# The product of two weights in plain fp32, spread from the first scores to the first block, and two PSUM banks for the group outputs

## The diff under test

- `w34` is multiplied in plain fp32: one matmul in place of three, on the operands as they come from memory. The splitting of `w3T` and `wout` on ScalarE and VectorE is gone, and each of the 8 tiles of `w3T` has its own place.
- The 32 quarters are spread over slots 0 to 22, with one ahead of slot 0. A slot's first quarter stands between scores and transposes, its second one behind the transposes.
- Three large loads stand ahead of the small ones that the first scores wait for.
- For odd groups up to 19 the output goes to bank U, which the first block uses later; the product with v waits for the addition of two groups ago.
- The first five of the eight `w1`, `w2` tiles are split in slots 13 to 21 (before: 21 to 25), the others in 25, 27 and 29.

```diff
-    W_SLOT, W_END, B_SLOT = 2, 22, 23
+    B_SLOT = 23
     def w34_pieces(s):
-        return range((s - W_SLOT) * 8 // 5, (s - W_SLOT + 1) * 8 // 5) if W_SLOT <= s < W_END else range(0)
+        if s < 0:
+            return range(1)
+        return range(1 + s * 31 // B_SLOT, 1 + (s + 1) * 31 // B_SLOT) if s < B_SLOT else range(0)
...
-    W12_SLOT = (21, 22, 23, 24, 25, 26, 28, 29)
+    W12_SLOT = (13, 15, 17, 19, 21, 25, 27, 29)
...
+        def o_bank(s):
+            return U if s % 2 == 1 and s < B_SLOT - 3 else O
+        def o_free(s):
+            return evacs_to(s - 2 if s < B_SLOT - 2 else s - 1)
...
             load_qk(0)
+            load_w3(0)
+            load_wout(0)
             load_qk(1)
             load_v(0)
-            sp.wait_ge(parted, 2)
+            load_wout(1)
             for h in range(2):
                 sp.wait_ge(padded, 3 * h + 1)
                 for part in range(2):
+                    sp.wait_ge(parted, part + 1)
                     sp.dma_start(kb[64 + part:65 + part, h, :].bitcast(F32),
...
-                load_w3(h)
+                load_wout(2 + h)
+            load_w3(1)
...
# TensorE, probs_v
-                if s >= 1:
-                    pe.wait_ge(x_ready, evacs_to(s - 1))
+                if s >= 2:
+                    pe.wait_ge(x_ready, o_free(s))
...
# TensorE, w34_piece
                 if quarter == 0:
-                    pe.wait_ge(w3T_lo, n + 1)
+                    pe.wait_ge(w3_in[n], 16)
...
                 for fb in range(2 * quarter, 2 * quarter + 2):
-                    if n == 0:
-                        pe.wait_ge(wout_lo, fb + 1)
-                    for x, (a, b) in enumerate(PASSES):
-                        mm = pe.matmul(ps[:, Y + n % 2, :], w3T[n % 4][:, a, fb, :], wout[:, fb, b, :],
-                                       start=(fb == 0 and x == 0), stop=(fb == FT - 1 and x == 2))
+                    if n == 0 and fb % 2 == 0:
+                        pe.wait_ge(wout_in[fb // 2], 16)
+                    mm = pe.matmul(ps[:, Y + n % 2, :], w3T[n][:, fb, :], wout[:, fb, :],
+                                   start=(fb == 0), stop=(fb == FT - 1))
...
# TensorE, up_b
+                    if n == 0:
+                        pe.wait_ge(x_ready, evacs_to(B_SLOT - 4))
...
# TensorE, order of a slot
+            for w in w34_pieces(-1):
+                w34_piece(w)
             for s in range(SLOTS):
                 if s < GROUPS:
                     scores(s)
                 early, late = halves(b_pieces(s))
-                for w in w34_pieces(s):
+                first, second = halves(w34_pieces(s))
+                for w in first:
                     w34_piece(w)
                 for m in early:
                     b_piece(m)
                 if 1 <= s <= GROUPS:
                     probs_transpose(s - 1)
+                for w in second:
+                    w34_piece(w)
...
# ScalarE and VectorE, weights(s): the splits of wout and w3T are gone
-                for i in range(2 * s, 2 * s + 2) if s < 4 else ():
-                    wout_hi_part(i)
-                if s in (0, 2, 4, 6):
-                    w3T_hi_part(s // 2)
                 for n in w34_ends(s - 1):
                     w34_hi_part(n)
-                for n in w34_ends(s - 2):
-                    if n + 4 < FT:
-                        w3T_hi_part(n + 4)
```

More of the change, by code:

```diff
@@ L131, in fused_kernel @@
         LATE = place[0]
-        xs, XS_PLACE = at("xs", [P, 2, 2, KT, CB], F32R)
+        xs, _ = at("xs", [P, 2, 2, KT, CB], F32R)
         us, _ = at("us", [P, 2, 2, CB], F32R)
@@ L144, in fused_kernel @@
         probs, _ = at("probs", [P, 2, 896], F32)
-        pT, PT_AT = at("pT", [P, 2, 2, 1024], F32R)
+        pT, _ = at("pT", [P, 2, 2, 1024], F32R)
         assert place[0] <= nc.sbuf_usable_end, place[0]
-        cum, _ = at("cum", [HEADS, 4, S], F32, PT_AT)
-        cum_parts, _ = at("cum_parts", [HEADS, 2, S], F32R, PT_AT + 4 * 4 * S)
+        cum, _ = at("cum", [HEADS, 4, S], F32, W_AT)
+        cum_parts, _ = at("cum_parts", [HEADS, 2, S], F32R, W_AT + 4 * 4 * S)
         TILE_B = 2 * 2 * KT * P * 4
@@ L154, in fused_kernel @@
         w_raw = [at(f"w_raw{t}", [P, 2 * KT * P], F32, W_AT + t * TILE_B + HALF_B)[0] for t in range(FT2)]
[L157 to L163, removed]
+        w3T = [at(f"w3T{i}", [P, FT, P], F32, W_AT + 2 * TILE_B + i * HALF_B)[0] for i in range(FT)]
+        wout, _ = at("wout", [P, FT, DM], F32, W_AT + 6 * TILE_B)
         w34, _ = at("w34", [P, FT, 2, DM], F32R, W_AT + FT * TILE_B)
@@ L198, in fused_kernel @@
         o_ps, o_copied, x_part, x_ready = sem("o_ps"), sem("o_copied"), sem("x_part"), sem("x_ready")
[L200 to L203, removed]
+        wout_in = [sem(f"wout_in{i}") for i in range(4)]
+        w3_in = [sem(f"w3_in{i}") for i in range(FT)]
         w34_ps, w34_hi, w34_lo = sem("w34_ps"), sem("w34_hi"), sem("w34_lo")
@@ L273, in load_w3, with load_wout @@
             def load_w3(n):
-                if n >= 4:
-                    sp.wait_ge(w34_ps, n - 3)
-                sp.dma_start(w3_raw[n % 4][:, :], w3t[n]).then_inc(w3_in[n % 4], 16)
+                sp.dma_start(w3T[n][:, :, :].rearrange("p f n -> p (f n)"), w3t[n]).then_inc(w3_in[n], 16)
+            def load_wout(i):
+                sp.dma_start(wout[:, 2 * i:2 * i + 2, :],
+                             w_out[2 * i * P:(2 * i + 2) * P, :].rearrange("(i p) n -> p i n", p=P)).then_inc(wout_in[i], 16)
             def load_w12(t):
@@ L290, in _ @@
                 for part in range(2):
+                    sp.wait_ge(parted, part + 1)
                     sp.dma_start(kb[64 + part:65 + part, h, :].bitcast(F32),
                                  cum_parts[h:h + 1, part, :].bitcast(F32)).then_inc(cum_in[h], 16)
-                sp.dma_start(wout_raw[:, 4 * h:4 * h + 4, LO, :],
-                             w_out[h * DM:(h + 1) * DM, :].rearrange("(i p) n -> p i n", p=P)).then_inc(wout_in[h], 16)
-                load_w3(h)
+                load_wout(2 + h)
+            load_w3(1)
             sp.dma_start(cum_dram.rearrange("h a s -> h (a s)"),
@@ L304, in _ @@
                     load_v(p + 1)
-                if s in (0, 1):
+                if s < FT - 2:
                     load_w3(s + 2)
@@ L308, in _ @@
                     sp.dma_start(g_col[:, :], g).then_inc(g_in, 16)
-                if s in (4, 5):
-                    load_w12(s - 4)
+                if s in (9, 10):
+                    sp.wait_ge(cum_saved, 16)
+                    for h in range(2):
+                        sp.wait_ge(cum_in[h], 32)
+                    load_w12(s - 9)
                 if grp == 2 and p + 1 < PAIRS:
@@ L314, in _ @@
                     load_cum(2 * p + 2)
-                for n in w34_ends(s):
-                    if n + 4 < FT:
[L317 to L321, removed]
+                if s in (12, 17, 22):
+                    sp.wait_ge(w34_ps, {12: 4, 17: 6, 22: FT}[s])
+                    for t in {12: (2, 3), 17: (4,), 22: (5, 6, 7)}[s]:
                         load_w12(t)
@@ L495, in probs_v @@
                             c0 = kt * P + 64 * side
-                            mm = pe.matmul(ps[:, O, side * P:(side + 1) * P].rearrange("p (a n) -> p a n", a=2),
+                            mm = pe.matmul(ps[:, o_bank(s), side * P:(side + 1) * P].rearrange("p (a n) -> p a n", a=2),
                                            vv[:, p % 2, kt, side * P:(side + 1) * P], flat[:, :, c0:c0 + 64],
@@ L505, in probs_v @@
                     for part in (HI, LO):
-                        mm = pe.matmul(ps[:, O, c0:256], vv[:, p % 2, kt, side * P:(side + 1) * P],
+                        mm = pe.matmul(ps[:, o_bank(s), c0:256], vv[:, p % 2, kt, side * P:(side + 1) * P],
                                        flat[:, part, kt * 256 + c0:kt * 256 + 256],
@@ L672, in copy_o @@
                     act.activation(act_T[64 * side:64 * side + 64, p % BATCH_PAIRS, tok:tok + n],
[L673 to L682, removed]
+                                   ps[64 - 64 * side:128 - 64 * side, o_bank(s), c0:c0 + n], ACT.Copy).then_inc(o_copied, 1)
             def w34_hi_part(n):
@@ L705, in xs_hi @@
                 act.wait_ge(x_ready, evacs_to(batches_for(c)))
-                if c == 0:
-                    act.wait_ge(w34_ps, FT)
                 if c >= 2:
@@ L786, in _ @@
                     b_piece(m)
[L787 to L791, removed]
                 if 1 <= s <= GROUPS:
@@ L795, in _ @@
                     head_q(1)
-                if s < B_SLOT:
+                if s <= B_SLOT:
                     weights(s)
@@ L902, in add_o @@
                     c0 = P * side if grp == 2 else 0
-                    ins = dve.tensor_tensor(x, ps[rows, O, c0:c0 + n], x, ALU.add)
+                    ins = dve.tensor_tensor(x, ps[rows, o_bank(s), c0:c0 + n], x, ALU.add)
                     ins.then_inc(x_part if grp == 2 else x_ready, 1)
@@ L909, in add_o @@
```

(4 more changed lines are left out.)

## What the kernel has to compute

```python
# q, k, v: [4, 8, 576, 64]; f: [4, 8, 576]
scores = scale * np.matmul(q, k.transpose(0, 1, 3, 2))
cum = np.cumsum(np.log(np.clip(f, 0.0001, 1.0)), axis=-1)
scores = np.where(causal, -1e9, scores + cum[..., :, None] - cum[..., None, :])
attn = softmax(scores)
x = np.matmul(attn, v)                        # -> [2304, 512]
h = (x @ w1) * (x @ w2) @ w3                  # w1, w2: 512 x 1024; w3: 1024 x 1024
x = h @ w_out                                 # w_out: 1024 x 512
xn = x / np.sqrt(np.mean(x * x, axis=-1, keepdims=True) + 1e-6) * rms_g
out = silu(xn @ w_gate) * (xn @ w_val) @ w_out2    # 512 x 1536, 1536 x 512
```

## Where the time went without the edit

| | before |
|---|---|
| time, median of 3 runs | 1028.44 us (1028.11 to 1029.95) |
| the profiled execution: time, span | 1028.72 us, 1026.8 us |
| granted TensorE clock, mean | 0.995 |
| TensorE (PE) busy | 988.6 us, 96% |
| VectorE (DVE) busy | 498.7 us, 49% |
| ScalarE (ACT) busy | 429.0 us, 42% |
| GpSimd (POOL) busy | 242.7 us, 24% |

### One profiled run, no edit

How to read it: one execution, slowest core, us unless ns; L and a number is a source line. 1 busy time by engine, 2 the same in 40 slices (tenths; PEclk the granted TensorE clock), 3 DMA queues, 4 the chain that set the end, 5 groups by cost and what they waited for, 6 DMA issues and landing times.

```text
span 1026.8 us, 17335 instructions
## 1 busy us (share of the span) xinstructions
PE 988.6 (96%) x6506; PEld 937.8 (91%) x6506; DVE 498.7 (49%) x1220; ACT 429.0 (42%) x1025; POOL 242.7 (24%) x326
## 2 busy tenths in 40 slices
PE   3889889999999999999999999999999999999998
PEld 2777789999999999999999999999999999999997
DVE  7877777667676766754566643211212212112111
ACT  4765657556555656643344442211312212112111
POOL 6455635554454444417100000000000000000000
PEclk9999989999999999999999999999999999999999
DMA  7423321111111121003002310100100100100001
GB/s 279 148 94 119 132 72 48 64 63 60 34 58 64 63 63 63 1 21 94 11 15 89 103 42 1 32 1 1 31 0 0 31 0 0 31 0 17 14 0 31
DMA packets 23787, 51.06 MB, mean 50 GB/s; under 512 B 2092, under 2 KB 11308, under 8 KB 23720
## 3 DMA queue, kind: packets, MB, share of 16 engines
q1 hardware_dynamic: 23720, 50.19, 14.6%
HBM read 45.30 MB, written 4.87 MB: 49 GB/s over the span
## 4 chain that ended last, share of the span: by engine, by line
PE 90%; DVE 4%; ACT 3%; issue 2%; DMA 1%; SPq 0%; DVEq 0%; ACTq 0%
PE ps L601 29%; PE ps L539 19%; PE ps L611 15%; PE ps L554 9%; PE ps L480 4%; PE ps L506 3%; PE ps L466 3%; PE ps L521 3%; PE ps L458 2%; PE ps L496 2%; DVE probs L874 1%; ACT pT L662 1%; ACT probs L652 1%; ACT wtile L702 1%; DMA wout_raw<-w_out 1%
## 5 line engine op out<-in xcount | busy, mean ns | idle before, releaser
L601 PE MATMUL ps<-xc,wtile 128*128 128x384 f32 x1728 | 311.1, 336 | 0.0
L601 PEld LDWEIGHTS ps<-xc,wtile 128*128 128x128 f32 x1728 | 301.6, 188 | 5.1
L539 PE MATMUL ps<-xs,wtile 128*128 128x256 f32 x1728 | 230.9, 287 | 4.3 <-DVE xs L946 3.5
L539 PEld LDWEIGHTS ps<-xs,wtile 128*128 128x128 f32 x1728 | 216.5, 192 | 6.1 <-DVE wtile L940 3.7
L1068 DVE TENSOR_TENSOR prod_c<-ps,prod_c 128x384 f32<-128x384 f32 x72 | 40.2, 558 | 293.3 <-PE ps L601 293.3
L611 PE MATMUL ps<-wod,uc 128*128 128x512 f32 x648 | 160.6, 393 | 0.0
L611 PEld LDWEIGHTS ps<-wod,uc 128*128 128x128 f32 x648 | 120.5, 188 | 23.5 <-DVE uc L1071 1.3
L386 POOL TENSOR_SCALAR probs<-probs,row_inv 128x128 f32<-128x128 f32 (+2 forms) x144 | 81.9, 580 | 220.7 <-DVE row_inv L884 220.6
L652 ACT ACTIVATE probs<-probs,row_min 128x128 f32<-128x128 f32 (+2 forms) x144 | 84.1, 585 | 87.1 <-DVE row_min L874 86.1
L554 PE MATMUL ps<-us,w 128*128 128x256 f32 x864 | 116.0, 283 | 0.4 <-DVE us L1000 0.4
L818 ACT ACTIVATE prod_c<-ps 128x384 f32<-128x384 f32 x72 | 35.4, 492 | 180.4 <-PE ps L601 180.4
(11 more groups left out here) (84 smaller groups left out, 1070.6 us busy)
## 6 DMA issues: line engine op xcount, KB each, us to landing
qk_raw<-qk SPq DMA_DIRECT2D x32, 608.0 KB, 3.9
w_raw<-w_gv SPq DMA_DIRECT2D x12, 512.0 KB, 3.5
v_raw<-v_l SPq DMA_DIRECT2D x16, 320.0 KB, 4.3
out<-act_T SPq DMA_DIRECT2D x18, 256.0 KB, 2.7
w_raw<-w3t SPq DMA_DIRECT2D x8, 512.0 KB, 5.0
w_raw<-w SPq DMA_DIRECT2D x8, 512.0 KB, 5.4
wo_raw<-wo SPq DMA_DIRECT2D x12, 256.0 KB, 2.6
wout_raw<-w_out SPq DMA_DIRECT2D x2, 1024.0 KB, 6.8
```

The lines of the kernel that those rows point to most:

```text
L539: mm = pe.matmul(ps[:, up_bank(n), j * CB:(j + 1) * CB], up_w(t, a, j, kt), xs[:, c % 2, b, kt, :], start=(kt == 0 and x == 0), stop=(kt = ...
L601: mm = pe.matmul(ps[:, slot + j, 0:CC], up_w(t, a, j, kt), xc[:, b, kt, :], start=(kt == 0 and x == 0), stop=(kt == KT - 1 and x == 2))
```

## A guess before measuring

Until the first block at 130.52 us TensorE waits in short pieces for VectorE and ScalarE, then is nearly full. Slots 2 to 22 save 9 us, the block 2: 11, taken as 10.5, giving 1018 us, range 1010 to 1026.

## On the chip

New time over old: 0.9827, so faster.

| | before | after |
|---|---|---|
| time, median of 4 runs | 1028.79 us | 1011.48 us (1010.43 to 1012.46) |
| ratio | | 0.9827 (95%: 0.9813 to 0.9841) |
| the profiled execution: time, span | 1028.72, 1026.8 us | 1011.94, 1009.4 us |
| TensorE busy | 988.6 us, 96% | 991.1 us, 98% |

The change makes the kernel 17.3 us faster. TensorE is busy for 2.5 us more and the span is 17.4 us shorter, so about 20 us of idle time are gone.

What follows compares the result with a forecast made beforehand.

Steps and rivals of the forecast that it cites:

- A plain product takes 0.85 us, bounded by 0.69 and 1.0: Plain fp32 product of 512 columns on TensorE: no row priced it; bounded at 0.69 to 1.0 us, 0.85 taken.
- The four passes that the Trainium skill counts: Skill's count for true fp32: a product would take 0.92 us and a slot 4.7 before waits; no row showed it.
- The rival of 1.3 us: Strongest way to slower: plain product 1.3 us, slot 5.75 us of TensorE, 21 slots 121, kernel 1039 us; chance of slower 0.10.
- Five slots hold 22.7 us of TensorE's work: Attention slots: 6.74 quarters of two products, 11.5 us, plus 11.2 of other work make 22.7 us, 4.54 a slot.
- 4.8 us a slot with waits left, 9 us less for slots 2 to 22: Slots 2 to 22: 4.8 us each with waits left, 101 us instead of about 110, 9 us less.
- The first scores come 1 to 2 us later, and slot 2 where it was: Start: small transfer behind three more large ones, 1 to 2 us later, given back as the split no longer delays slot 2.
- 2 us less at the first block, because quarters run up to it: First block: its twelve products took 2.90 us after 3.5 us of idling; quarters now run up to it, 2 us less.
- The two banks save about 2 us of each five slots: Early slots: two banks remove the wait for the previous addition, 6.9 and 3.8 us over some ten slots.
- the middle term of the forecast: Slots 2 to 22, from TensorE's need in a slot: 101 us instead of about 110, 9 us less.
- the two at the ends: Start: delay of 1 to 2 us, given back by slot 2; first block: 2 us less.

## Afterwards

### Why the prediction was right

Forecast were 1018 us (1010 to 1026) and faster; 1011.5 us were measured, so the direction and the range held, and the gain was 17.3 us instead of 10.5.

The main cause: from its first scores to the start of the first block, the stage of the first layer that begins in slot 23, TensorE waited 20.0 us before the change and 3.5 us after it, and from slot 2 to slot 12 it does not wait at all. (A slot is one step of the attention part of the program, a quarter a fourth of a `w34` tile.) Its waits before, 10.7 to 130.6 us, without the one ahead of the first scores (total us, times, longest):

```profile
PE ps L496 <- DVE act_T L903: 5.6, 4, 2.1
PE ps L458 <- DVE row_min L874: 4.3, 1, 4.3
PE ps L539 <- DVE xs L946: 3.5, 1, 3.5
PE ps L506 <- DVE act_T L903: 3.5, 4, 1.4
PE ps L521 <- DVE wout L919: 1.7, 1, 1.7
PE ps L480 <- POOL probs L386: 0.9, 1, 0.9
PE ps L466 <- DVE row_min L874: 0.5, 1, 0.5
```

It takes two parts of the change to turn that into time. Doing the splits of `w3T` and `wout` again on ScalarE and VectorE, with TensorE's work as after, cost 13 us (1024.7 us): they delay the minimum of the next scores, on which TensorE then waited 11.0 us instead of 2.1. But the plain product without splits and with the rest undone saved only 3 us (1026.2 us), since its 32 quarters take 1.72 us each instead of 1.38, 11 us more of TensorE's time. What made up for that was above all where the quarters stand: with the old slots alone put back the kernel took 1019.0 us, 7.5 us more. The new slots hold three quarters ahead of slot 2 and two in slot 22, where TensorE waits in part anyway, and the three early ones bring it to its full rate sooner: slot 2's scores take 1.53 us, and 2.74 without them.

Point by point:

- *A plain product takes 0.85 us, bounded by 0.69 and 1.0.* It took 0.86. No row stood behind the choice of 0.85 within the bound, so that it came so close was partly luck. The four passes that the Trainium skill counts (FP8 and Floating Point Precision, TensorE Precision Notes) agree with that: 0.86 us is four times 0.215, against 0.229 for a rounded product of before; the trace times the product and does not show the passes. The rival of 1.3 us did not come.
- *Five slots hold 22.7 us of TensorE's work.* Slots 2 to 7 and 7 to 12 took 22.6 us each with seven quarters: 12.0 for them and 10.5 for the rest, where 11.2 had been taken, a little too much.
- *4.8 us a slot with waits left, 9 us less for slots 2 to 22.* In slots 2 to 12 no wait was left (4.52 us a slot); in slots 12 to 22 some was (4.59, with six and seven quarters in each five). From the scores of slot 2 to the first block it took 99.2 us instead of 110.0: 10.8 us less.
- *The first scores come 1 to 2 us later, and slot 2 where it was.* The scores came 1.4 us later, but slot 2 came 2.8 us earlier. This is one of the mis-sized terms: the forecast gave back the delay and no more. Before, TensorE waited 4.3 us for the minimum of the scores of slot 1, which stood behind splits of `wout` and `w3T` on VectorE (1.78 and 1.21 us in the chain of waits from 15.94 us on). With the splits done again slot 2 came at 21.3 us instead of 17.7.
- *2 us less at the first block, because quarters run up to it.* From the block's start to slot 27 it took 3.6 us less, 21.3 instead of 24.9. This is the other mis-sized term, and the reason given for it covers the smaller part. With the splits of `w1` and `w2` put back to their late slots, and quarters still running up to the block, the stretch took 23.9 us: TensorE's busy time had fallen from 23.4 to 21.2 us, as the granted clock rose from 0.82 to 0.93, but it was idle for 2.7 us there. The other 2.5 us came with the early splits of `w1` and `w2`, to which the forecast gave no term.
- *The two banks save about 2 us of each five slots.* The waits did go, but with one bank alone put back the kernel took 1014.5 us, 3.0 us more with intervals that meet, and TensorE waited 5.1 us for the additions up to 125 us instead of 8.0 before the change. So part of what the forecast counted for the banks came with the splits' removal; the banks' own share is not clear of the noise.

The three stretches add up: 2.8 + 10.8 + 3.6 = 17.2 us of the 17.4 by which the span is shorter. So the middle term of the forecast, TensorE's need in a slot, was sound, and the two at the ends were too small. The time fell within the range, 1.5 us from its lower end.

The order within a slot (second quarter behind the transposes) made no difference, and the early splits of the first layer gained 3.3 us at the block and lost 2.4 in the slots ahead of it. How the gain divides among the parts cannot be said in sums: put back singly they cost 13.2 (splits), 7.5 (spread), 3.0 (bank), 2.1 (first layer's splits) and 0.6 us (order), 26 us together and more than the 17.3 us gained. The plain product itself adds 11 us of TensorE's time, and the last three of these differences are not clear of the noise. The earlier loads were not put back by themselves, so their share is not shown.

### What to carry to other kernels

More time on the busiest engine can shorten a kernel while that engine still waits: count what it needs in a stretch, and compare it with the stretch's length. Once the others are out of its way the engine's own need is the limit, and then it matters to put the added work where it would wait anyway, ahead of the first results and at the change from one stage to the next. In these runs filled gaps also went with a faster TensorE behind them: slot 2's scores took 1.53 us behind early quarters and 2.74 us without them. And a gain at the change of stage can have more than one cause; here most of it came from work of another engine that had been moved ahead of it.

### What the runs showed of the hardware

At the start the record of the granted clock does not tell TensorE's rate. In the kernel after it reads 1.00, the full level, from 8 to 12 us, where the first quarter took 3.75 us after 8.1 us of idling; the same work takes 1.72 to 1.88 us later. The row below shows that window: its bounds, its length, TensorE's busy time, the busy time of the other engines, and third from the end the granted clock.

```profile
8.00:12.00 4.00, 3.75 (x4) 1.18 (x4) 2.57 (x6) 0.00 (x0) 3.81 (x4) 1.00 1.02 381
```

VectorE's split of q, `L845`, takes longer where it begins during GpSimd's subtraction `L372`. Timeline of the kernel after:

```profile
95.59 1.42 POOL L372 TENSOR_TENSOR ka<-qk_raw,ka 64x576 fp32r<-64x576 f32 x1
...
96.58 1.11 DVE L845 SCALAR_TENSOR_TENSOR qb<-qk_raw,qa 64x640 fp32r<-64x640 f32 x1
...
105.47 1.41 POOL L372 TENSOR_TENSOR ka<-qk_raw,ka 64x576 fp32r<-64x576 f32 x1
105.49 2.07 DVE L845 SCALAR_TENSOR_TENSOR qb<-qk_raw,qa 64x640 fp32r<-64x640 f32 x1
```

Both times VectorE ends 0.68 us after GpSimd, whether it began with it or 1 us later; from slot 2 on, where the subtraction had ended before, the same split took 0.81 or 0.82 us in both kernels. The other way round, at 162.36 us, VectorE began first and took 0.81 us, and the subtraction took 1.99 us. Only the very first pair, at 8 us, does not fit. The Trainium skill (GPSIMD Engine Reference, Specifications) states that GpSimd shares SBUF interfaces with VectorE and contends with VectorE instructions that have two SBUF inputs, as this split has; the trace agrees. Between slot 2 and the first block two of eight splits of q were drawn out in this way before the change and seven of eight after it (five with the splits of `w3T` and `wout` done again), so the change also has a cost on VectorE. The longer split stands ahead of the 0.5 us that TensorE waited in slot 22.
